# The stores of the first phase move to ScalarE's queue, and POOL takes the up weights ahead of the down weights

## What was changed

In the first phase ScalarE now issues the three kinds of stores (`keep_s2`, `keep_w2`, `keep_w1`), at places in its own order of work; SyncE issues only loads, and the load of the down weights of unit u+2 stands where that of u+1 stood before, behind the load of the up weights of u+2. On POOL the turn is now: up sums, low parts of the up weights, down sums, low parts of the down weights. On ScalarE the cut of the down sums and of the up sums stands ahead of the cut of the down weights. The functions `keep_*` are the same but for the engine. Afterwards the order is as before.

```diff
@@ -673,14 +654,6 @@
             done = []
             for u in range(-1, U):
                 n = u + 1
-                if 1 <= u <= U_M:
-                    keep_s2(u - 1)
-                if 0 <= u < U_M:
-                    keep_w2(u)
-                if n < U_M:
-                    keep_w1(n)
-                if u == KEEP_GATES_AT:
-                    keep_gates()
                 if is_fast(n) and (n - FIRST[PHASE[n]]) % U_E == 0:
                     load_gates(n)
                 if own_w1(u + 3) and make_s_at(u + 3) == u:
@@ -689,7 +662,11 @@
                     load_w1(u + 4)
                 if own_w1(u + 2) and make_s_at(u + 2) == u:
                     load_w1(u + 2)
-                if u >= 0 and n < U and not is_fast(n):
+                if u + 2 < U_M:
+                    load_w2(u + 2)
+                if u == KEEP_GATES_AT:
+                    keep_gates()
+                if U_M <= n < U and not is_fast(n):
                     load_w2(n)
                 if first_fast(n + 1):
                     for j in range(3):
@@ -908,12 +885,18 @@
                 if v_ == 0:
 
                     split_s_lo(n)
-                if v_ < U and not is_fast(v_):
+                    split_w2_lo(0)
+                    make_s2(0)
+                elif v_ < U_M:
+                    if own_w1(n):
+                        split_s_lo(n)
+                    make_s2(v_)
                     split_w2_lo(v_)
-                if own_w1(n):
-                    split_s_lo(n)
-                if v_ < U_M:
-                    make_s2(v_)
+                else:
+                    if v_ < U and not is_fast(v_):
+                        split_w2_lo(v_)
+                    if own_w1(n):
+                        split_s_lo(n)
                 i, done, sums = combine_at(u)
                 for j in sums:
                     combine(i, done, j)
...
@@ -1388,6 +1371,25 @@
                     act.wait_ge(seven_done, 7 * SEVENS[n])
                 act.activation(w2_hi(n)[:, :, :], w2_raw[:, :, :], ACT.Copy).then_inc(w2_hi_s, 1)
 
+            def keep_w1(n):
+                act.wait_ge(w1_lo_a, n + 1)
+                act.wait_ge(w1_lo_s, 4 * n + 4)
+                act.dma_start(kept_w1[n, :, :, :], w1_op[n % 2].rearrange("p v j c f -> p v (j c f)").bitcast(f32))\
+                    .then_inc(w1_kept[n % 2], 16)
+
+            def keep_w2(n):
+                act.wait_ge(w2_lo_s, 4 * n + 4)
+                act.dma_start(kept_w2[n, :, :, 0:3 * W2_BLK],
+                             w2_op[:, n % 2, :, :, :].rearrange("p v i d -> p v (i d)")[:, :, 0:3 * W2_BLK].bitcast(f32))\
+                    .then_inc(w2_kept[n % 2], 16)
+
+            def keep_s2(n):
+                act.wait_ge(s2_hi_s, n + 1)
+                act.wait_ge(s2_lo_s, n + 1)
+                for v_, part in enumerate((s2_hi(n), s2_sum(n))):
+                    act.dma_start(kept_w2[n, :, v_, 3 * W2_BLK:].rearrange("p (j d) -> p j d", j=4),
+                                 part).then_inc(s2_kept[n % 2], 16)
+
             def split_s2(n):
                 act.wait_ge(s2_made, 4 * n + 4)
                 wait(act, s2_kept[n % 2], 32 * (n // 2))
@@ -1575,6 +1577,8 @@
                     gate_copy()
                 if here_e:
                     elu_e(u, E12)
+                if 0 < u < U_M:
+                    keep_s2(u - 1)
                 if own_w1(n + 1):
                     split_w1_a(n + 1)
                 if here_e:
@@ -1585,26 +1589,36 @@
                     for r in LOGIT_LATE:
                         act.wait_ge(logit_t, ROUNDS)
                         logit_copy(r)
+                if 0 <= u < U_M:
+                    split_s2(u)
+                    if own_w1(n + 1):
+                        split_w1_s(n + 1)
                 if n < U and not is_fast(n):
                     split_w2(n)
+                if 0 <= u < U_M:
+                    keep_w2(u)
                 if here_e:
                     elu_hi(u, E12, H12, c12[u % 2][:, :])
-                if own_w1(n + 1):
+                if u >= U_M and own_w1(n + 1):
                     split_w1_s(n + 1)
-                if 0 <= u < U_M:
-                    split_s2(u)
                 if u == 0:
                     act.wait_ge(top_ready, 1)
                     act.activation(prob, logits[:, :, :], ACT.Exp, bias=top_neg[:, :]).then_inc(prob_made, 1)
                 if n < U:
                     for x in x_splits(n):
                         split_x(*x)
+                if n == U_M:
+                    keep_s2(u)
                 if is_fast(n):
                     seven_hi(n, T_H11)
                     seven_hi(n, T_H22)
                 elif n < U and not is_elu(n):
                     if n > 0:
                         relu_11(n)
+                    if n == 0:
+                        keep_w1(0)
+                    if n + 1 < U_M:
+                        keep_w1(n + 1)
                     relu_21(n)
                     relu_22(n)
                 elif n < U:
```

More of the change, by code:

```diff
@@ L562, in load_w2 @@
                 sp.dma_start(w2_raw[:, :, :], src).then_inc(w2_in, 16)
[L564 to L581, removed]
             def keep_gates():
```

## The computation

```python
for e in range(E):                     # E = 8, w1[e] 512 x 1024, w2[e] 1024 x 512
    h = np.maximum(x @ w1[e], 0.0)
    out += P[:, e:e + 1] * (h @ w2[e])
...
h = x @ w_in                           # 512 x 2048
g = np.where(h > 0.0, h, alpha * (np.exp(np.minimum(h, 0.0)) - 1.0))
return g @ w_out                       # 2048 x 512
```

## Baseline

| | before |
|---|---|
| time, median of 3 | 2274.8 us |
| profiled execution, span | 2278.2 us, 2276.3 us |
| busy share of the span: PE, DVE, ACT, POOL | 90%, 72%, 37%, 67% |
| first phase, 400 to 560 us: PE busy, POOL busy, granted clock | 124.9 us, 92.1 us, 0.87 |
| same stretch: DMA share, rate | 0.59, 212 GB/s |
| second phase, 900 to 1300 us: PE busy, granted clock | 393.5 of 400 us, 1.00 |
| first and last down sum on POOL (L810, 32 units) | 153.1 and 865.1 us |
| PE idle before the down product (L1156), 240 to 880 us | 113.5 us in 26 waits |
| ACT idle before the first cut of the up weights (L1372), same stretch, ended by the load | 238.8 us in 27 waits |
| written to HBM | 122.24 MB |

### Its profile

How to read it: one execution, slowest core, us unless ns; L and a number is a source line. 1 busy time by engine, 2 the same in 40 slices (tenths; PEclk the granted TensorE clock), 3 DMA queues, 4 the chain that set the end, 5 groups by cost and what they waited for, 6 DMA issues and landing times. The chain is left out here.

```text
span 2276.3 us, 32385 instructions
## 1 busy us (share of the span) xinstructions
PE 2045.5 (90%) x10993; PEld 1908.2 (84%) x10993; DVE 1635.8 (72%) x2434; ACT 847.4 (37%) x1618; POOL 1526.4 (67%) x1688
## 2 busy tenths in 40 slices
PE   8977878787778789999999998999999999989999
PEld 7866767676667678999999987889999999978898
DVE  5766656565555556688888876878888888778876
ACT  5852233222222222222222225652222222256775
POOL 5655566565556554777777787847877777869663
PEclk9998888889888889999999999999999999989999
DMA  9634655655555557677777762148777777722221
GB/s 154 125 118 166 230 185 198 219 207 209 203 213 215 201 211 249 221 247 260 253 254 258 251 224 75 56 141 267 261 245 254 256 251 262 237 65 66 89 69 56
DMA packets 257870, 439.47 MB, mean 193 GB/s; under 512 B 61898, under 2 KB 127852, under 8 KB 253612
## 3 DMA queue, kind: packets, MB, share of 16 engines
q1 hardware_dynamic: 255532, 434.55, 57.6%
q0 software_dynamic: 864, 2.36, 0.5%
q10 hardware_dynamic: 1312, 0.49, 0.1%
HBM read 315.11 MB, written 122.24 MB: 192 GB/s over the span
## 5 line engine op out<-in xcount | busy, mean ns | idle before, releaser
L1082 PE MATMUL psum<-x_hi_a,w_op 128*128 128x384 f32 x1296 | 442.8, 342 | 29.1 <-DVE c L1775 15.8
L840 POOL TENSOR_TENSOR h_op<-elu_all,h_op 128x384 fp32r<-128x384 f32 x359 | 362.4, 1028 | 141.3 <-ACT h_op L1412 141.3
L1085 PE MATMUL psum<-x_hi_a,w_op 128*128 128x384 f32 x1296 | 438.2, 338 | 0.0
L1084 PE MATMUL psum<-x_lo_a,w_op 128*128 128x384 f32 x1296 | 437.7, 338 | 0.0
L1156 PE MATMUL psum<-w_op,h_op 128*128 128x512 f32 x672 | 292.2, 435 | 118.4 <-DVE acc L1823 115.6
L1412 ACT ACTIVATE h_op<-elu_all 128x384 fp32r<-128x384 f32 x359 | 184.3, 523 | 570.3 <-POOL elu_all L835 204.9
L1703 DVE TENSOR_TENSOR xT<-psum,xT 128x768 f32<-128x768 f32 x248 | 234.9, 951 | 81.5 <-PE psum L1176 78.0
L1157 PE MATMUL psum<-w_op,h_op 128*128 128x512 f32 x672 | 285.1, 424 | 0.0
L1158 PE MATMUL psum<-w_op,h_op 128*128 128x512 f32 x672 | 284.2, 423 | 0.0
L1082 PEld LDWEIGHTS psum<-x_hi_a,w_op 128*128 128x128 f32 x1296 | 246.3, 190 | 41.8 <-DVE c L1775 19.5
L1156 PEld LDWEIGHTS psum<-w_op,h_op 128*128 128x128 f32 x672 | 141.3, 210 | 155.3 <-DVE acc L1823 125.4
(11 more groups left out here) (168 smaller groups left out, 4494.1 us busy)
## 6 DMA issues: line engine op xcount, KB each, us to landing
w_op<-kept_w SPq DMA_DIRECT2D x256, 512.0 KB, 4.9
w_op<-kept_w SPq DMA_DIRECT2D x128, 768.0 KB, 5.6
kept_w<-w_op SPq DMA_DIRECT2D x32, 1792.0 KB, 9.8
w_raw<-in_moe_w_dram SPq DMA_DIRECT2D x64, 512.0 KB, 10.5
kept_w<-w_op SPq DMA_DIRECT2D x32, 768.0 KB, 5.6
kept_w<-xT SPq DMA_DIRECT2D x48, 512.0 KB, 3.8
w_raw<-in_moe_w_in_dram SPq DMA_DIRECT2D x24, 512.0 KB, 3.4
w_raw<-in_moe_w_out_dram SPq DMA_DIRECT2D x24, 512.0 KB, 3.7
```

What stands on the lines that cost most here:

```text
L840: pool.tensor_tensor(lo, seven_raw(q), hi.bitcast(f32), ALU.subtract).then_inc(sevens_lo, 1)
L1082: pe.matmul(d, wh[:, w, c, :], xh[:, c, :], start=(first and c == 0), stop=False, skip_group_check=more)
L1084: pe.matmul(d, wh[:, w, c, :], xl[:, c, :], start=False, stop=False, skip_group_check=more)
L1085: mm = pe.matmul(d, wl[:, w, c, :], xh[:, c, :], start=False, stop=(c == 1), skip_group_check=more)
```

## A guess before measuring

A loop between the first DMA queue and POOL was taken to bound the first phase: 12.8 + 1.3 + 6 us gives 20.1 us a unit, 2.6 us gained in 29 units, 75 us; forecast 2200 us, range 2140 to 2248.

## Timing with the edit

The kernel now needs 1.8% less time.

The changed kernel takes 2231.1 us (median of 4 runs, 2229.5 to 2234.2) against 2274.0 us, the median of the first three runs of the kernel before and a fourth: a ratio of 0.9817, 95% interval 0.9802 to 0.9831, 43 us less. The prediction's direction and range held; the gain was 43 us and not 75.

The account below looks back on a forecast made before the run.

Parts of the forecast that it names:

- The loop: First phase: a loop between the first DMA queue and POOL, not TensorE, sets the time; 21.86 us in the unit read.
- The whole turn in the loop: First phase: the next up load now stands behind the down load, which waits for the low parts POOL makes last.
- Length of the turn: First phase, POOL: 16 operations take 12.8 us (542.29 to 555.12 us), then one issue of 1.3 us.
- Landing: First phase: two 512 KB loads, against stores in the other queue, land between 3.4 and 9.9 us; taken as 6 us.
- the other way out: Loads still land after 9.9 us, stores sharing the 16 engines: 24.0 us a unit, 2315 us; slower given 0.09.
- Units gained: First phase: 20.1 us a unit against 21.9 and a mean of 23.0; 2.6 us gained in each of 29 units, 75 us.
- ScalarE: First phase: some 3 us more issuing per unit and one wait for POOL, costing nothing since it idled 5 to 10 us.
- The floor: First phase: a unit can't fall under about 18 us, the TensorE work at its present mean clock.

## Looking back

### Why the prediction was right in direction and too large

**Main cause of the gain.** Each unit of the first phase is a loop: POOL's turn (its work on weights from the start of the first up sum, the take-up, until it waits for the next up weights), the load of the next up weights (the up load), POOL again. Taking the stores out of the loads' queue and moving the large one (1792 KB, the up operands) ahead shortened the landing of that load, from its issue to the next take-up, from 10.4 to 6.4 us, while the part from take-up to issue grew from 12.6 to 15.5 us. The difference, 1.1 us in each of 27 units, is 30 us; another 13 us came in the first units, of which two took 26.1 and 25.4 us and now take 19.7 and 21.6 us. With the stores moved and the loads as in the changed kernel, but POOL and ScalarE in the old order, the kernel gained 28 us (2245.5 us); the new order of POOL and ScalarE alone cost 81 us (2354.1 us); the whole change gave 43 us.

**The loop.** The prediction said that this loop sets the time and not TensorE. That held. Where the up load was issued ahead of the down load, so that it no longer waited for the end of POOL's turn, the unit fell to 15.5 us and the kernel to 2054.1 us.

**The whole turn in the loop.** The prediction said that the up load would now wait for POOL's last operation, behind the load of the down weights (the down load). That held: it goes out 0.5 us after the end of the turn. This is also what the change left unused, 177 us: the kernel before had issued the up load ahead of the down load, where only the stores held it back, and the change took the stores away and put the down load in their place.

**Length of the turn: the step that failed.** "POOL's 16 operations, 12.8 us", read off one unit of the old order, and 1.3 us of issue: 14.1 us. Measured 15.5 us. Of this, 0.4 us was there before the change: the unit read was among the shortest, and the mean turn of the kernel before is 13.2 us. The new order made it 14.9 us, 1.65 us more, which the prediction had put at nothing. Of these, 1.17 us is a new wait, since the low parts of the up weights now follow directly on the sums and ScalarE's cut of them takes 1.06 us in between. In one unit laid side by side (12.8 and 15.05 us) another 1.0 us is one operation on the down sums that took 1.71 us instead of 0.75. That operation began while VectorE ran its 1.49 us subtraction for the down sums; whether that is why it took longer was not tested, and it took 1.7 us in some early units of the kernel before as well. From the end of the turn to the issue of the up load it was 0.6 us on average and not 1.3.

**Landing.** Taken as 6 us between bounds of 3.4 and 9.9 us, measured 6.4 us; so the other way out, that the load still lands after 9.9 us and the kernel takes 2315 us, did not come. That 6 us was so close is in part luck: it was a choice between bounds, and it was to come from the queue alone. With the stores moved and the old order of POOL and ScalarE the landing was 8.8 us; the other 2.4 us came with the new order. The two loads are not alone: with all stores cut to 128 columns the landing was 4.95 us. The Trainium skill, "DMA: Bandwidth & Descriptors", section "Issuing engines are not separate DMA queues", states that DMAs from different engines run on the same 16 DMA engines and interleave, so that issuing from several engines only saves the issuing time. The first half agrees with the 1.4 us of competition seen here. From the second half the measurement differs: with the same bytes, the stores issued by ScalarE, and the down load put ahead of the up load, the landing of the load fell by 1.6 us (10.4 to 8.8) and the kernel by 28 us, although the issue of the load came 1.2 us later in the unit (12.6 to 13.8). In the one queue the load stood behind the unit's stores, the largest of them 1.5 us ahead of it; from ScalarE that store goes out 3.9 us ahead and from another queue. These two effects, and what the swap of the loads does to the landing, were not taken apart.

**What the order does.** The prediction gave the order of POOL no role but its length. Its use is elsewhere: with the stores on ScalarE the large store goes out after 7.5 us of the turn instead of 9.9, and leads the load by 8.0 us instead of 3.9; the landing falls by 2.4 us (8.8 to 6.4 us) at 1.7 us of later issue. Cutting this store to a fourteenth of its bytes brought 51 us in the old order and 6.5 us in the new one. With it cut, the landings of the two orders still differed by 0.7 us, so some 1.7 of the 2.4 us go with this store; what the rest comes from was not tested.

**Units gained.** 20.1 us a unit was forecast, 21.9 us measured: 1.4 us of it the turn and its issue, 0.4 us the landing. At 20.1 us the 27 units would have gained 2.9 us each, 78 us; 1.8 us each, 48 us, did not come, and 13 us in the first units did: 43 us.

**ScalarE.** Its 3 us of issuing and its wait for POOL should cost nothing. No trace shows a cost of the issuing: in the kernel where the up load came first, ScalarE still did all this in units of 15.5 us, and POOL's new wait of 1.17 us does not come from it, as the cut in question began when POOL's sums were there. In the kernel where the up load came first POOL waited 2.5 us for this cut in one unit; whether the issuing has a part in that was not tested.

**The floor.** "The unit can't fall under about 18 us" was wrong. It took TensorE's work at the granted clock of 0.87. When TensorE had no waits left, the granted clock in the same stretch was 1.00 and the unit 15.5 us. The kernel before shows it too: in 400 us of its second phase TensorE was busy 393.5 us, at a granted clock of 1.00.

### What to carry to other kernels

When a load closes a loop, ask three things of it: what stands ahead of it in its queue, what the wait of the one ahead is, and which large transfer is in flight when it goes out. Here the second was worth 177 us; the other two brought 43 us, net of what the longer wait before the issue cost. An order of operations is not only a length: a new order opens gaps that other work had filled (1.2 us here) and moves the transfers that hang on it, and its worth can change sign with the queue it feeds and with the transfers that share the engines (81 us lost with the stores in the loads' queue, 14 us gained with them on ScalarE, 30 us lost again once the large store was cut to a fourteenth of its bytes).

### What the runs showed of the hardware

- A floor worked out from busy time at a reduced granted clock did not hold: from 400 to 560 us TensorE was busy 127.8 us at a mean granted clock of 0.89 with a wait of 3.7 us on average (5.0 us at most) in each unit, and 160.0 us at 1.00, in 809 instead of 560 matmul records, in the kernel without these waits.
- The DMA engines moved 307 GB/s there, where 211 GB/s had gone with a median of 5.6 us from issue to landing of the up and down loads; 5 us apart instead of back to back, they took 4.2 us at the higher rate, not longer.
